# A twelfth place for streamed weights, wider w2 matmuls, and a changed start, in an attention and mixture layer

### Which function is being tuned?

```python
# 1. attention with a window of 128: q, k, v are (4, 8, 576, 64)
scores = q @ k.T / 8 + slope[h] * (-|i - j|), only 0 <= i - j < 128
x = (softmax(scores) @ v).transpose(0, 2, 1, 3).reshape(2304, 512)

# 2. soft mixture: 8 experts with 4 slots each; w1 (8, 512, 1024), w2 (8, 1024, 512)
logits = x @ phi                                   # (2304, 32)
d = softmax(logits, axis=0); slot_input = d.T @ x  # (32, 512)
for e in range(8):
    slot_out[e] = relu(slot_input[e] @ w1[e]) @ w2[e]
x = softmax(logits, axis=1) @ slot_out             # (2304, 512)

# 3. gated projection; w_in (512, 2048), w_out (2048, 512)
h = x @ w_in
out = (h * clip(h + 3, 0, 6) / 6) @ w_out
```

### What does the change do?

**The twelfth place.** `weight_extra` is one more place of 16 KB a partition, over attention's turned probabilities (pt_d, pt_p), o_t and part of x_held, where combine_t lies later. Piece 11 (the fourth of w2) goes there instead of place 0: its first half (over the probabilities) right behind piece 10, its second when the slot sums, turns and routes of attention are through. Pieces 12 to 15 then go to places 0 to 3, each when that place's w1 piece is used. hid_masked moves to place 4, which nothing is loaded into any more, and its memset waits for the fifth w1 piece. Since combine_t lies under piece 11, DVE's copies of the combine weights wait for that piece, and TensorE turns them behind it.

**w2's matmuls.** Each of the four side by side now takes another of the eight rows of chunks and all 512 output columns, so a piece is 8 matmuls of 512 columns instead of 32 of 128. The four partial sums are folded by four short matmuls with a stacked identity, which also turn them; DVE copies the bank in two halves ahead of them.

**Waits by half.** Each half of a piece has its own semaphore, and TensorE waits for it ahead of that half.

**The start.** k's loads of tiles 0 and 1 are issued by ACT; the exps of unit 0 stand ahead of the copy of q's second turned tile on ACT; k's second turned tile is copied by DVE behind the masks of unit 1.

```diff
@@ -48,6 +48,7 @@
...
     PIECES = 2 * E
+    SPARE_SLOT = PIECES - RING - 1
     XRING = 7
@@ -96,16 +97,18 @@
...
     tail = early + 2 * SLOT
+    ring.append(place("weight_extra", [P, KC * F], tail))
     comb_t = place("combine_t", [P, N], tail, f32r)
-    hid_m = place("hid_masked", [P, E * (FC * SLOTS + SPE)], tail + 9216)
+    hid_m = place("hid_masked", [P, E * (FC * SLOTS + SPE)], ring_at + SPARE_SLOT * SLOT)
     slot_m = place("slot_masked", [P, E * (KC * SLOTS + SPE)], tail + 17536)
...
     comb4 = place("combine4", [P, 2, TILES, 2, 2, SLOTS], tail + 21760)
-    so = place("slot_out", [P, P], tail + 26880)
+    so = place("slot_out", [P, D], tail + 21760)
     hid = place("hid", [P, CHUNK], tail + 27392)
...
     rtot = place("rtot", [P, 1], tail + 28672)
+    stack = place("stacked_ident", [P, SLOTS], tail + 26880)
@@ -134,7 +137,7 @@
...
         phi_zeroed, phi_in = sem("phi_zeroed"), sem("phi_in")
-        ring_in = [sem(f"ring_in{i}") for i in range(RING)]
+        ring_in = [[sem(f"ring_in{i}_{half}") for half in range(2)] for i in range(RING + 1)]
         win_in = [sem(f"w_in_in{n}") for n in range(2 * KC)]
@@ -205,13 +208,21 @@
...
+        def slot_of(n):
+            return n if n <= RING else n - RING - 1
+        def landed_of(n, i):
+            return ring_in[slot_of(n)][i], 16 if n <= RING else 32
         def piece(n):
             src = w1[n] if n < E else w2[n - E]
-            return src.rearrange("(c p) f -> p c f", p=P), ring[n % RING][:, :].rearrange(
+            return src.rearrange("(c p) f -> p c f", p=P), ring[slot_of(n)][:, :].rearrange(
                 "p (c f) -> p c f", f=src.shape[1])
-        WIN_SLOT = PIECES % RING
+        WIN_SLOT = SPARE_SLOT + 1
         WOUT_SLOT = WIN_SLOT + 2
+        COMBINE_AT = RING - E
         assert 4 <= WIN_SLOT and WOUT_SLOT + 2 <= EARLY_RING
@@ -232,6 +243,9 @@
...
                 for src, dst, landed in ((q, q_in, q_ld), (k, k_in, k_ld)):
+                    if n < 2 and dst is k_in:
+                        continue
                     sp.dma_start(dst[0:ROWS[t], n % 2, :, :], src[b, :, t * P:t * P + ROWS[t], :].rearrange(
@@ -245,7 +259,7 @@
...
                 sp.dma_start(dst[:, i * half:(i + 1) * half, :], src[:, i * half:(i + 1) * half, :])\
-                  .then_inc(ring_in[n % RING], 16)
+                  .then_inc(landed_of(n, i)[0], 16)
@@ -253,9 +267,14 @@
...
                     sp.wait_ge(av_done, UNITS)
-                if n >= RING:
-                    sp.wait_ge(ring_used, n - RING + 1)
+                if n > RING:
+                    sp.wait_ge(ring_used, n - RING)
                 for i in range(2):
+                    if n == RING and i == 1:
+                        sp.wait_ge(slots_summed, BATCHES)
+                        sp.wait_ge(o_turned, NT)
+                        sp.wait_ge(routed, NT)
                     load_half(n, i)
@@ -351,7 +370,8 @@
...
             pool.memset(slot_m[:, :], 0.0).then_inc(late_zeroed, 1)
-            pool.memset(hid_m[:, :], 0.0).then_inc(late_zeroed, 1)
+            pool.wait_ge(ring_used, SPARE_SLOT + 1)
+            pool.memset(hid_m[:, 0:E * FC * SLOTS], 0.0).then_inc(late_zeroed, 1)
             pool.wait_ge(ring_used, E)
@@ -406,20 +426,25 @@
...
+            for n in range(2):
+                act.dma_start(k_in[:, n, :, :], k[0, :, n * P:(n + 1) * P, :].rearrange("h p d -> p h d"))\
+                   .then_inc(k_ld[n], 16)
             turn_q(0)
...
                     copy_out(m // 2 - 2)
-                if m % 2 == 1 and turns_in(m - 1) is not None:
+                if m % 2 == 1 and m > 1 and turns_in(m - 1) is not None:
                     turn_k(turns_in(m - 1))
...
                     copy_probs(m - 1)
+                if m == 0:
+                    exps(0)
                 if turns_in(m) is not None:
                     turn_q(turns_in(m))
-                if m < UNITS:
+                if 0 < m < UNITS:
                     exps(m)
@@ -586,6 +611,11 @@
...
                     mask(m)
+                if m == 1:
+                    dve.wait_ge(k_turned, 2)
+                    dve.tensor_copy(k_t[:, 1, :, :], k_bank(1)[:, :].rearrange("p (a m) -> p a m", m=P))\
+                       .then_inc(k_copied, 1)
                 if m == 4:
@@ -648,11 +678,14 @@
...
             def copy_combine(b):
+                if b == 0:
+                    dve.wait_ge(ring_used, RING + 1)
                 dve.wait_ge(comb_turned, b + 1)
...
+            dve.tensor_reduce(stack[:, :], ident[:, :].rearrange("p (j s) -> p s j", s=SLOTS), AX.X, ALU.add)
             split_combine(0)
@@ -669,7 +702,8 @@
...
             dve.wait_ge(ring_used, 2 * E)
-            dve.tensor_copy(so[:, :], bank[2][:, 0:P]).then_inc(so_copied, 1)
+            for i in range(2):
+                dve.tensor_copy(so[:, i * CHUNK:(i + 1) * CHUNK], bank[2][:, i * CHUNK:(i + 1) * CHUNK])                   .then_inc(so_copied, 1)
             dve.wait_ge(so_turned, 1)
@@ -922,8 +956,9 @@
...
                 _, w = piece(n)
-                pe.wait_ge(ring_in[n % RING], 32 * (n // RING + 1))
                 for c in range(KC):
+                    if c % 2 == 0:
+                        pe.wait_ge(*landed_of(n, c // 2))
                     for j in range(QUADS):
@@ -937,20 +972,27 @@
...
             pe.wait_ge(hid_ready, 1)
             for n in range(E):
                 _, w = piece(E + n)
-                pe.wait_ge(ring_in[(E + n) % RING], 32 * ((E + n) // RING + 1))
-                for c in range(FC):
+                for i in range(2):
+                    pe.wait_ge(*landed_of(E + n, i))
                     for j in range(QUADS):
-                        ins = pe.matmul(bank[2][SLOTS * j:SLOTS * (j + 1), 0:P], hid_view[:, n, c, :],
-                                        w[:, c, j * P:(j + 1) * P], start=(n == 0 and c == 0),
-                                        stop=(n == E - 1 and c == FC - 1), tile_position=(0, SLOTS * j))
+                        c = QUADS * i + j
+                        ins = pe.matmul(bank[2][SLOTS * j:SLOTS * (j + 1), :], hid_view[:, n, c, :], w[:, c, :],
+                                        start=(n == 0 and i == 0), stop=(n == E - 1 and i == 1),
+                                        tile_position=(0, SLOTS * j))
                 ins.then_inc(ring_used, 1)
-                if n < BATCHES:
-                    turn_combine(n)
-            occupy(2, bank[0])
-            pe.wait_ge(so_copied, 1)
-            pe.transpose(bank[3][:, 0:P], so[:, :], ident[:, :]).then_inc(so_turned, 1)
+                for b in range(BATCHES):
+                    if n == max(COMBINE_AT, COMBINE_AT - 1 + b):
+                        turn_combine(b)
+            occupy(3, bank[0])
+            for c in range(KC):
+                pe.wait_ge(so_copied, c // 2 + 1)
+                ins = pe.matmul(bank[3][:, c * SLOTS:(c + 1) * SLOTS], so[:, c * P:(c + 1) * P], stack[:, :],
+                                start=True, stop=True)
+            ins.then_inc(so_turned, 1)
             occupy(2, bank[0])
...
             pe.wait_ge(comb_copied, BATCHES)
```

### What does the profiler show before the change?

How to read it: one execution, slowest core, us unless ns; L and a number is a source line. 1 busy time by engine, 2 the same in 40 slices (tenths; PEclk the granted TensorE clock), 3 DMA queues, 4 the chain that set the end, 5 groups by cost and what they waited for, 6 DMA issues and landing times.

```text
span 438.9 us, 10447 instructions
## 1 busy us (share of the span) xinstructions
PE 422.9 (96%) x3882; PEld 351.2 (80%) x3882; DVE 230.9 (53%) x697; ACT 212.5 (48%) x601; POOL 69.9 (16%) x112
## 2 busy tenths in 40 slices
PE   7799999999999999997998999999999999999996
PEld 6688888878888876677777888888888888888885
DVE  4458685877678666140454444354444445344442
ACT  3878777777777711000645434433434434443431
POOL 1233133223223302000667000000000000000000
PEclk9999999999999999998999999999999999999999
DMA  9948978797797393999910101010000101010101
GB/s 182 272 128 250 267 220 239 234 262 214 206 285 207 105 348 127 387 386 397 397 50 2 48 1 48 0 48 0 24 24 0 48 0 48 0 48 0 48 1 49
DMA packets 75495, 61.42 MB, mean 140 GB/s; under 512 B 57792, under 2 KB 57792, under 8 KB 75456
## 3 DMA queue, kind: packets, MB, share of 16 engines
q1 hardware_dynamic: 75456, 60.89, 45.7%
HBM read 56.16 MB, written 4.72 MB: 139 GB/s over the span
## 4 chain that ended last, share of the span: by engine, by line
PE 87%; DVE 5%; ACT 4%; issue 2%; DMA 1%; POOL 0%; SPq 0%; DVEq 0%
PE probs_turned L1004 23%; PE out_turned L1004 22%; PE scores L775 7%; PE probs_turned L784 4%; PE scores L945 4%; PE out_turned L800 4%; PE scores L986 4%; PE routes L831 3%; PE scores L928 3%; PE out_turned L804 3%; ACT probs L400 2%; PE turns L815 2%; PE turns L758 2%; PE scores L741 1%; PE turns L748 1%
## 5 line engine op out<-in xcount | busy, mean ns | idle before, releaser
L693 DVE SCALAR_TENSOR_TENSOR g<-u,scores 128x512 f32<-128x512 f32 x72 | 49.5, 688 | 106.8 <-ACT u L438 106.8
L443 ACT ACTIVATE g_hi<-g 128x512 fp32r<-128x512 f32 x72 | 45.5, 632 | 114.5 <-PE out_turned L1004 113.8
L400 ACT ACTIVATE probs<-probs,rowmin 128x128 f32<-128x128 f32 (+1 forms) x160 | 62.0, 391 | 3.5 <-DVE rowmin L511 3.5
L1004 PE MATMUL probs_turned<-w_out_hi,g_hi 128*128 128x512 f32 x144 | 57.2, 397 | 1.5 <-ACT g_hi L443 1.2
L1004 PE MATMUL probs_turned<-w_out_lo,g_hi 128*128 128x512 f32 x144 | 56.9, 395 | 0.0
L1004 PE MATMUL probs_turned<-w_out_hi,g_lo 128*128 128x512 f32 x144 | 56.0, 389 | 0.0
L1004 PE MATMUL out_turned<-w_out_hi,g_hi 128*128 128x512 f32 x144 | 56.0, 389 | 0.0
L1004 PE MATMUL out_turned<-w_out_hi,g_lo 128*128 128x512 f32 x144 | 56.0, 389 | 0.0
L1004 PE MATMUL out_turned<-w_out_lo,g_hi 128*128 128x512 f32 x144 | 56.0, 389 | 0.0
L699 DVE TENSOR_TENSOR g_lo<-g,g_hi 128x512 fp32r<-128x512 f32 x72 | 50.7, 704 | 2.8 <-ACT g_hi L443 2.8
L438 ACT ACTIVATE u<-scores 128x512 f32<-128x512 f32 x72 | 41.9, 581 | 2.1 <-PE scores L986 2.1
(11 more groups left out here) (137 smaller groups left out, 661.8 us busy)
## 6 DMA issues: line engine op xcount, KB each, us to landing
weight_ring<-in_moe_w_dram SPq DMA_DIRECT2D x32, 1024.0 KB, 7.3
out_dram<-y SPq DMA_DIRECT2D x18, 256.0 KB, 2.0
q_in<-in_q_dram SPq DMA_DIRECT2D x16, 256.0 KB, 4.1
k_in<-in_k_dram SPq DMA_DIRECT2D x16, 256.0 KB, 4.4
v_in<-in_v_dram SPq DMA_DIRECT2D x16, 256.0 KB, 3.6
weight_ring<-in_moe_w_in_dram SPq DMA_DIRECT2D x8, 512.0 KB, 12.4
weight_ring<-in_moe_w_out_dram SPq DMA_DIRECT2D x4, 1024.0 KB, 15.2
q_in<-in_q_dram SPq DMA_DIRECT2D x4, 128.0 KB, 4.9
```

The lines of the kernel that those rows point to most:

```text
L400: act.activation(probs[0:R, m % 2, h, :], probs[0:R, m % 2, h, :], ACT.Exp, bias=rowmin[0:R, m % 2, h:h + 1], scale=-1.0, accum_out=rsum[0 ...
L443: act.activation(g_hi[:, p % 2, :], g_sb[:, p % 4, :], ACT.Copy).then_inc(ghi_ready, 1)
L693: dve.scalar_tensor_tensor(out=g_sb[:, p % 4, :], in0=u_sb[:, p % 2, :], scalar=6.0, in1=bank[p % 4], op0=ALU.min, op1=ALU.mult).then_inc( ...
L1004: ins = pe.matmul(bank[4 + kk][:, :], g[:, p % 2, cols], w[:, c, :], start=(p == 0 and i == 0 and a == 0), stop=(p == FPAIRS - 1 and i == ...
```

### How long did it take before?

| what | value |
|---|---|
| median of three runs | 442.54 us (440.99 to 442.86) |
| profiled execution | 440.78 us, span 438.9 us, clock 0.996 |
| TensorE busy | 422.9 us, 96% of the span |
| DVE, ACT, POOL busy | 53%, 48%, 16% |
| HBM read, written | 56.16 MB, 4.72 MB |
| attention, mixture, projection | about 0 to 168, 168 to 217, 217 to 439 us |

### What was predicted before the run?

Bound by TensorE in attention and the last projection, in w2 by late instructions, data and work ending together. -6.97 + 0.5 + 0.1 - 0.65 = -7.0 us from 442.54 gives 435.5 us; range 433.3 to 439.7 (8 in 10).

### What happened to the run time?

The kernel now needs 1.3% less time.

The changed kernel takes **435.55 us**, the median of four runs (435.23 to 436.03). Beside them the kernel before took 441.76 (439.88 to 442.86): a ratio of 0.987, interval 0.9841 to 0.990: 1.3% less, clear of no change. The 35 executions of the kernel before that are on record lie in two groups, 21 from 439.88 to 441.17 us (granted clock 0.996 to 1.00) and 14 from 442.17 to 443.30 (0.992 in most), so a median of three or four of them can lie in either. Over all 35 it is 440.87, over the ten of the changed kernel 435.37 (434.77 to 436.03), which makes the gain 5.5 us. The profiled execution took 436.03 us with a span of 434.3, against 440.78 and 438.9: 4.75 us less.

What follows compares the result with a forecast made beforehand.

Steps and rivals of the forecast that it cites:

- The wide matmuls: w2 stage: 512-column matmuls remove the instruction gaps and the clock's fall; 17.16 us instead of 24.13, -6.97 us.
- (c): w2: 512-column matmuls run only two abreast, stage 31.3 us instead of 24.13, kernel slower at 449.7 us; chance 0.05.
- (e): w2: three matmuls abreast in effect, 0.57 us a group, stage 4.4 us longer than forecast, 439.9 us; chance 0.04.
- rival (a): Compact or first chunk: a block of instructions is still late, price 4.2 us, kernel at 439.7 us; chance 0.12.
- The twelfth place: Weight stream: a piece fits the idle DMA stretch, later transfers come 5.3 us sooner; no own term, lets others count.
- rival (b): Weight stream: the extra place brings nothing, its second half waiting longer on SyncE; kernel at 440.1 us; chance 0.05.
- The fold: After w2: two copies of 256 columns for one of 128, four short matmuls for one transpose; +0.5 us.
- The start: Start of attention: exps put ahead of the second q copy let the probabilities' turn begin sooner; -0.65 us.
- Between -0.5 and +0.5 I take 0: Start: k's loads on ACT's queue may bring k up to 0.5 us sooner, q as much later; taken as 0.
- the 4.5: Start: q's transposes coming later than 4.5 us was named as a sign of a wrong prediction.
- The first exp: Start, on ACT: expected at about 9.0 us, where it was 9.65, as a sign of a right prediction.
- The small edits at nothing: Middle: hid_masked's memset and the moved combine transposes cost nothing; waits by half, 16 more wait points, +0.1 us.

### Why the prediction came out as it did

**The median, 435.5 against 435.55.** It is closer than its steps, and that is luck. The forecast took 7.0 us off 442.54, a median of three; over all executions the kernel before is at 440.87 and the gain 5.5, so the level hid 1.5 us of error in the sum. The prediction's other figure, 433.8 for a profiled run like the first, met 436.03. The terms as measured add up: -6.62 for w2, +1.01 for the fold and +0.16 for the start by the medians are -5.45.

**The wide matmuls, -6.97.** Right in mechanism, 0.35 too much in size: -6.62. Four records side by side take (7.07 - 3.57)/8 = 0.4375 us, as taken, but each of the four stretches between combine turns takes 0.07 to 0.10 more than its groups: a piece alone takes 1.85, one of four in a row 1.77. Rivals (c) and (e) fall, and in this kernel rival (a) too: with 256 instructions in the stage no block is late, in w2 or behind it. Its price was real, though: with narrow matmuls a block is late at compact, by 0.66 and 1.36 us. The Trainium skill's 3.07 times for four packed row tiles at 512 columns ("TensorE: Matmul & The Clock Gate", section Measured speedup vs the span model) is short of full overlap; here, with column tiles, 512 columns take twice the 0.219 of 256, so no loss grows with the width. What such a matmul takes alone no run here shows, so the factor itself isn't tested. The skill's statement that crossing from one block of instructions to the next is mostly hidden ("Runtime: NRT & Kernel Launch", section Instruction fetch mechanics) doesn't hold in w2 with full DMA queues: the three gaps of 1.48, 1.20 and 0.76 us moved with the block, and with the queues run down the second shrank and the third was gone.

**The twelfth place, no term of its own.** Right: without it 4.0 us are lost, on w_out as named; with it ACT waits 1.71 for TensorE, and rival (b) falls. The two edits need each other: against the 441.12 of before in those runs, the place with narrow matmuls brings 0.7 us, the wide matmuls without the place 1.6, both together 5.6.

**The fold, +0.5.** Mis-sized: w2's end to compact grew by 1.01. The copies take 0.47 more (0.76 for 0.29), about as said, but run beside idle matmuls that lengthen the chain by 0.23 (0.87 for 0.64). The four short matmuls were put at nothing: their eight records take 0.81 us on the chain, where the transpose took 0.11; in the trace their eight weight loads, of 128 columns each for 32 of output, take 0.97 together. The idle matmuls behind them add the last 0.08.

**The start, -0.65.** The step that failed: by the medians it is +0.16, in the two profiles of the changed kernel w1 starts 0.96 and 0.31 later than before. "Between -0.5 and +0.5 I take 0" priced k's loads by landing times alone. q's turn did start 0.68 later (4.70 for 4.02), past the 4.5 that the prediction gave as a sign of being wrong; what was missing is what TensorE does meanwhile: it ran dry and its next matmuls took twice as long, till past 10 us in the first profile. The first exp came at 9.94, not at about 9.0. The exps' part of the term was right in sign: with k's copy on DVE it is 0.98 by the medians, for 0.65.

**The small edits at nothing** (memset, combine order, waits by half): none shows on the chain, and w1 takes 14.02 as before.

### What carries over to other kernels?

Count instructions as a load on the DMA queues: a stage of many short matmuls can run dry of code just when the weight stream is fullest, and gaps that come every so many instructions tell it. Two late resources at one place (code and data here) may have to be relieved together: each alone brought 0.7 and 1.6 us, both 5.6. A load moved to another queue took its time from the one beside it here, and what that delayed broke the train of TensorE's work. Before a forecast is set against a median of three, look how far the executions of one kernel lie apart. The version that beats both kernels is the changed one with k's loads left on SyncE, 434.09 us.

### What did the runs show of the hardware?

- TensorE takes its program in blocks of 256 instructions: gaps lie 127 or 128 records (two instructions each) apart, 16 records more ahead of them moved all four by 16, and 768 instructions fewer are 23 packets on the instruction queue for 26. With the DMA queues at a share of 1.03 to 1.05 a block came 0.66 to 1.56 us late in w2 and compact, 2.50 in one case, and in others not at all. With the queues run down one gap was 0.38 and the next was gone.
- Four column groups of 32 run side by side at 512 output columns as at 256: four records in 0.4375 us against 0.219.
- At the program's start, TensorE's records take about twice as long although the granted clock reads 1.00. A break of 0.61 us ahead of the first real matmul kept them slow for some 4 us longer; with 0.22 us of waiting instead (six idle matmuls) the scores at 7.48 took 1.16, not 2.08.
